# Token tiles of 512, 512, 512, 384 and 384 in place of four of 512 and one of 256

## The diff under test

Both feed-forward layers take tiles of 512, 512, 512, 384 and 384 tokens. TensorE and GpSimd loop over tiles 1 and 2 and have tiles 3 and 4 written out (before: a loop over tiles 1 to 3, and tile 4). VectorE and ScalarE have every tile written out (before: a loop over tiles 1 and 2). The places in X that finished output tiles take are listed anew: tile 2's output now takes the place of tile 1's, once that is stored.

```diff
-TILES_T = -(-TOK // NT)
-NT_LAST = TOK - (TILES_T - 1) * NT
+WIDTHS = (NT, NT, NT, 384, 384)
+TILES_T = len(WIDTHS)
+assert sum(WIDTHS) == TOK
+NT_LAST = WIDTHS[-1]
...
-    return tuple(NT if t < TILES_T - 1 else NT_LAST for t in (tile - 1, tile, tile + 1))
+    return tuple(WIDTHS[min(max(t, 0), TILES_T - 1)] for t in (tile - 1, tile, tile + 1))
+
+
+def start_of(t):
+
+    return sum(WIDTHS[:t]) if isinstance(t, int) else t * NT
...
-        return self.X3[:, k, bass.ds(t * NT, n)]
+        return self.X3[:, k, bass.ds(start_of(t), n)]
...
         tile(0, True, widths_of(0))
-        with pe.Fori(1, T - 1) as t:
+        with pe.Fori(1, T - 2) as t:
             tile(t, False, widths_of(1))
-        tile(T - 1, False, widths_of(T - 1))
+        for t in range(T - 2, T):
+            tile(t, False, widths_of(t))
...
-        with act.Fori(1, T - 2) as t:
-            tile(t, False, False, widths_of(1))
-        tile(T - 2, False, False, widths_of(T - 2))
-        tile(T - 1, False, True, widths_of(T - 1))
+        for t in range(1, T):
+            tile(t, False, t == T - 1, widths_of(t))
...
-        with dve.Fori(1, T - 2) as t:
-            tile(t, False, False, widths_of(1))
-        tile(T - 2, False, False, widths_of(T - 2))
-        tile(T - 1, False, True, widths_of(T - 1))
+        for t in range(1, T):
+            tile(t, False, t == T - 1, widths_of(t))
...
-    homes = [min(t + 1, T - 2) for t in range(T - 1)] + [T - 1]
+    homes = [1, 2, 2, 3, 4]
...
-                elif f == 1 and last:
-                    keep(t - 1, homes[T - 2], back, T - 2)
                 elif f == 1:
-                    keep(t - 1, t, back)
+                    keep(t - 1, homes[t - 1], back, t - 1 if homes[t - 1] == homes[t - 2] else 0)
```

More of the change, by code:

```diff
@@ L908, in at @@
     def at(self, t, d, n):
-        return self.X3[:, d, bass.ds(t * NT, n)]
+        return self.X3[:, d, bass.ds(start_of(t), n)]
     def wait_kept(self, eng, t, d):
@@ L1319, in _ @@
         tile(0, True, False, widths_of(0))
-        with pool.Fori(1, T - 1) as t:
+        with pool.Fori(1, T - 2) as t:
             tile(t, False, False, widths_of(1))
-        tile(T - 1, False, True, widths_of(T - 1))
+        for t in range(T - 2, T):
+            tile(t, False, t == T - 1, widths_of(t))
     ctx.close()
@@ L1363, in store @@
             sp.wait_ge(out_kept, t * KC + parts.stop)
[L1364 to L1369, removed]
+            sp.dma_start(out_t.rearrange("(k p) t -> p k t", p=P)[:, parts, bass.ds(start_of(t), n)],
+                         X3[:, parts, bass.ds(start_of(home), n)]).then_inc(out_stored, 16)
+        for t in range(T - 1):
+            store(t, homes[t], slice(0, KC), WIDTHS[t])
         store(T - 1, homes[T - 1], slice(0, KC - 1), NT_LAST)
@@ L1465, in keep @@
                 dve.wait_ge(out_ready, t * KC + (d + 1))
-                dve.tensor_copy(X3[:, d, bass.ds(home * NT, n)], acc[d][:, 0:n]).then_inc(out_kept, 1)
+                dve.tensor_copy(X3[:, d, bass.ds(start_of(home), n)], acc[d][:, 0:n]).then_inc(out_kept, 1)
         def tile(t, first, last, widths):
@@ L1523, in _ @@
         tile(0, True, NT)
-        with pool.Fori(1, T - 1) as t:
+        with pool.Fori(1, T - 2) as t:
             tile(t, False, NT)
-        tile(T - 1, False, NT_LAST)
+        for t in range(T - 2, T):
+            tile(t, False, WIDTHS[t])
     ctx.close()
```

## What the kernel has to compute

```python
attn = softmax(q @ k.T / sqrt(64) + bias)          # 4 batches, 8 heads, 576 positions
x = (attn @ v)                                      # -> 2304 tokens x 512
h = x @ w_in                                        # 512 x 2048
x = (h * cos(h)) @ w_out                            # 2048 x 512
xn = x / sqrt(mean(x * x) + 1e-6) * rms_g
g = xn @ w_gate                                     # 512 x 1536
out = (silu(g) * (xn @ w_val)) @ w_out              # 1536 x 512
```

## The kernel as it stood

| | |
|---|---|
| median of 3 runs | 1189.08 us (1187.82 to 1189.23) |
| profiled execution, its own time | 1186.7 us |
| its span in the trace | 1184.9 us |
| mean granted TensorE clock | 0.995 |
| TensorE busy | 1154.0 us, 97% of the span, 6654 matmuls |
| VectorE, ScalarE, GpSimd busy | 661.4, 478.0, 473.3 us |
| chain that ended last | TensorE 88% |

### Profiler output for the unedited kernel

One profiled execution on the slowest core, in us unless ns is written; L12 is line 12 of the kernel. 1 busy time (PEld: TensorE's weight loads), 2 busy tenths in 40 slices (PEclk: granted clock), 3 DMA queues, 4 the chain that ended last, 5 costly groups with the idle time before them and its releaser, 6 DMA issues.

```text
span 1184.9 us, 19463 instructions
## 1 busy us (share of the span) xinstructions
PE 1154.0 (97%) x6654; PEld 944.8 (80%) x6654; DVE 661.4 (56%) x1454; ACT 478.0 (40%) x955; POOL 473.3 (40%) x470
## 2 busy tenths in 40 slices
PE   5889999999999999999999999999999999999998
PEld 2377777777778888888888888888888888888898
DVE  7988888888889974674685577533200200200111
ACT  7977778777733333333333333111111111111111
POOL 0067777777765352252252253643111111111111
PEclk9989999999999999999999999999999999999999
DMA  7835425253133200000000001331100000000000
GB/s 239 281 97 153 154 96 180 82 191 101 39 91 97 71 1 1 1 0 0 0 0 0 0 27 46 89 98 36 37 1 1 36 0 0 0 35 0 0 37 18
DMA packets 46160, 69.21 MB, mean 58 GB/s; under 512 B 3840, under 2 KB 24992, under 8 KB 46112
## 3 DMA queue, kind: packets, MB, share of 16 engines
q1 hardware_dynamic: 46112, 68.61, 18.4%
HBM read 53.26 MB, written 15.34 MB: 58 GB/s over the span
## 4 chain that ended last, share of the span: by engine, by line
PE 88%; DVE 4%; issue 3%; POOL 1%; DVEq 1%; DMA 1%; ACT 1%; SPq 0%; POOLq 0%; ACTq 0%
PE banks L877 13%; PE banks L879 13%; PE banks L878 13%; PE bank L877 9%; PE bank L879 9%; PE bank L878 9%; PE banks L550 7%; PE bank L592 6%; PE bank L576 5%; PE bank L598 2%; DVE hidden L245 1%; DVEq L245 1%; PE bank L572 1%; DVE hidden_last L245 1%; DVE raw_qk L1204 0%
## 5 line engine op out<-in xcount | busy, mean ns | idle before, releaser
L877 PE MATMUL banks<-x_high,w_high_rest 128*128 128x512 f32 (+1 forms) x560 | 207.1, 370 | 1.0 <-DVE raw_qk L1216 1.0
L1512 POOL TENSOR_TENSOR product<-X,product 128x512 fp32r<-128x512 f32 (+1 forms) x60 | 70.6, 1177 | 343.1 <-ACT product L1447 343.1
L879 PE MATMUL banks<-x_high,w_low_rest 128*128 128x512 f32 (+1 forms) x560 | 206.2, 368 | 0.0
L878 PE MATMUL banks<-x_low,w_high_rest 128*128 128x512 f32 (+1 forms) x560 | 206.1, 368 | 0.0
L1492 DVE TENSOR_TENSOR X<-X,banks 128x512 f32<-128x512 f32 (+1 forms) x60 | 38.0, 633 | 291.9 <-PE banks L879 291.9
L1280 POOL TENSOR_TENSOR product<-raw_qk,product 128x512 fp32r<-128x512 f32 (+1 forms) x80 | 97.5, 1219 | 236.9 <-ACT product L1149 236.9
L877 PE MATMUL bank<-product,w_high_rest 128*128 128x512 f32 (+1 forms) x400 | 148.0, 370 | 0.8 <-POOL product L1280 0.8
L879 PE MATMUL bank<-product,w_low_rest 128*128 128x512 f32 (+1 forms) x400 | 147.7, 369 | 0.0
L878 PE MATMUL bank<-product,w_high_rest 128*128 128x512 f32 (+1 forms) x400 | 147.7, 369 | 0.0
L697 DVE CUSTOM_DVE_ANT_0 probs<-banks,bias 128x576 f32<-128x576 f32 (+1 forms) x160 | 119.5, 747 | 15.0 <-PE banks L550 7.0
L645 ACT ACTIVATE probs<-probs,by_row 128x576 f32<-128x576 f32 (+1 forms) x160 | 123.4, 771 | 10.5 <-DVE by_row L697 9.0
(11 more groups left out here) (118 smaller groups left out, 2388.5 us busy)
## 6 DMA issues: line engine op xcount, KB each, us to landing
raw_qk<-in_qk SPq DMA_DIRECT2D x30, 576.0 KB, 3.8
bias_scratch<-bias_stage SPq DMA_DIRECT2D x36, 288.0 KB, 3.3
bias<-bias_scratch SPq DMA_DIRECT2D x32, 288.0 KB, 3.3
w_raw<-in_w_out SPq DMA_DIRECT2D x28, 256.0 KB, 2.6
values<-in_v SPq DMA_DIRECT2D x16, 320.0 KB, 4.1
w_raw<-in_w_in SPq DMA_DIRECT2D x16, 256.0 KB, 2.8
out_t<-X SPq DMA_DIRECT2D x4, 1024.0 KB, 4.4
w_raw<-in_w_gate SPq DMA_DIRECT2D x12, 256.0 KB, 3.2
```

The source lines that it names most:

```text
L877: nc.tensor.matmul(out, high, x_high, start=start, stop=False)
L878: nc.tensor.matmul(out, high, x_low, start=False, stop=False)
L879: return nc.tensor.matmul(out, low, x_high, start=False, stop=stop)
L1512: pool.tensor_tensor(sl[f % 2][:, 0:n], s[:, 0:n], sh[f % 2][:, 0:n].bitcast(F32), ALU.subtract).then_inc(s_split, 1)
```

## A guess before measuring

TensorE was taken to bound both feed-forward layers. Idle time 2.5 + 0.3 + 1.0 us and clock 1.7 us give 5.6 us, 5.3 taken, against about 0.3 us at the end: 1184.1 us, 1180.8 to 1187.6 in 8 of 10 cases.

## Timing with the edit

The edit saved 0.55% of the run time.

The changed kernel takes 1181.89 us (median of 4 runs, 1181.46 to 1182.89) against 1189.15 us of the kernel before on the same chip (4 runs, 1187.82 to 1190.05). The ratio is 0.9945, 95% interval 0.9934 to 0.9957: faster by 7.3 us of the medians.

A forecast was written before the change was run, and what follows sets the result against it.

The forecast's parts named there:

- TensorE's own stream: Both feed-forward layers: a 384-token matmul takes 0.173 us, a pair 0.347 us like a 512 and a 256; nothing removed.
- The idle time: Cosine layer's 256-token tile: TensorE idle 2.52, 0.32 and 1.02 us in three windows, nearly all removable.
- the squares should then be ready in time: Cosine layer's 384-token steps: 4.2 us per step lets GpSimd's squares, awaited once for 2.8 us before, arrive in time.
- the squares' gap: Cosine layer's 256-token tile: TensorE waits once for GpSimd's squares, 2.8 us; idle 2.52 and 0.32 us in the windows.
- the end gaps: Last window read of the cosine layer's 256-token tile: TensorE idle 1.02 us with VectorE busy 9.69 of 10 us.
- two loads that each had to fit: Cosine layer's small tile: squaring and scaling 512 tokens and splitting weights beside 2.9 us of matmuls per step; 4.2 us at 384.
- The clock: After the longest gap in the cosine layer's 256-token tile: granted clock 0.83 for one 10 us window, worth about 1.7 us.
- The written-out loops: VectorE and ScalarE: a few branches replaced by more instructions, counted as nothing because these engines have slack.
- a longer last copy and store: End of the kernel: last copy and store slightly longer, a loss of about 0.3 us.
- The total: Whole kernel: 1184.1 us predicted; chances faster by over 0.2% 0.80, within 0.2% 0.15, slower 0.05.

## Looking back

### Why the prediction was right

**The main cause.** The kernel got faster because the cosine layer lost its 256-token tile, whose steps were too short for the work beside them: the cosine layer takes 406.66 us in place of 412.88 us in the profiled executions. Of these 6.22 us, 0.64 us is only moved, since its last 12 matmuls run behind the border of the stage; 5.58 us is gained. In the old tile GpSimd squares 512 tokens of the tile before while VectorE brings each piece of h through the one angle buffer. One such turn took 3.85 us, TensorE's 24 matmuls of the step 2.88 us. After four such steps TensorE had a gap of 3.12 us and ran at half clock behind it. With the squares made for 64 tokens only, and everything else as before, this tile took 45.77 us in place of 49.91 us and the kernel 1183.2 us in place of 1189.27 us (ratio 0.9955, interval 0.9939 to 0.9972). With the scaling and the weight split made small as well it took 43.39 us, the last gaps went, and the cosine layer took 406.36 us, as short as in the changed kernel although the 256-token tile was still there.

**TensorE's own stream: right.** The prediction put a 384-token matmul on the line between the two known widths, 0.173 us, and so expected nothing from the stream. It measured 173.3 ns; a pair costs 346.7 ns, the same as a 512 and a 256. That was not sure beforehand: with tiles of 448 and 320 tokens the matmuls of 448 took 202.7 ns, 2.7 ns above the line.

**The idle time: right in place, short in size, and not all of it goes.** The prediction read 3.8 us of idle time from three windows and took nearly all as gain. Beyond the step of each width, TensorE lost 5.10 us there: 3.00 us at the averaging, 1.18 and 0.92 us near the end. The third gap was not counted. After the change 1.18 us remain. The step that failed is "the squares should then be ready in time": they are not. The 384-token tile that squares a 512-token one needs 4.67 us per turn of VectorE against 4.16 us of matmuls, and TensorE still waits, a gap of 1.17 us. So the squares' gap gave 2.0 us where 2.8 us (2.5 + 0.3) were forecast, and the end gaps 1.9 us where 1.0 us was. With 1.4 us of clock for 1.7, the cosine layer's sum is 5.3 us, the very figure of the forecast; that two misses cancel is luck.

**How the squares act: half seen.** The prediction treated GpSimd's and VectorE's work as two loads that each had to fit. GpSimd's load does matter in the 256-token tile: its own work in a turn is 3.36 us, over the 2.88 us of the matmuls. But in the 384-token tile it is 3.76 us and fits in 4.16 us, as forecast, and the turn is late all the same. What grew there is VectorE's clamp (the instruction that keeps the angle in its bounds), in the one chain that TensorE waits for: 1.33 us beside GpSimd's addition of squares, 0.36 us without. In the 256-token tile it is 1.27 us, and 0.30 us with small squares. The clamp ends 0.15 us after GpSimd's addition ends in the 256-token tile and 0.21 us after it in the 384-token tile. This is how the Trainium skill has it in "SBUF — State Buffer", section "SBUF: two separate sides": VectorE in a two-port mode and GpSimd share one pair of ports, and who comes second waits for the whole instruction of the other. The traces here agree in these end times; that the clamp runs in such a mode, no run here shows. No run parts the clamp's share of the 3.12 us gap from that of GpSimd's own load.

**The end gaps: one of the loads it named, not the other.** The prediction saw VectorE busy 9.69 of 10 us in the last window that it read, and named scaling and weight split as work there. With squares and scaling both cut the tile took 45.72 us, with the squares alone 45.77 us, so the scaling cost nothing that can be seen; cutting the weight split, on GpSimd and VectorE, took off another 2.33 us and both end gaps.

**The clock: right, a little smaller.** The prediction priced the stretch at the lower clock at 1.7 us. It was 15 matmuls of 213 in place of 120 ns, 1.4 us, and none is left. It follows the gap: when the averaging was moved two steps later, the time hardly changed (ratio 0.9991, interval 0.9982 to 1.0001), a gap of 3.19 us came near the end of the tile, and the half clock came behind that one.

**The written-out loops: nothing that is clear of noise.** With the loops of ScalarE and VectorE written out and the tiles as before the ratio was 0.9992, interval 0.9982 to 1.0001, which leaves room for up to 2.1 us. The stages of the changed kernel show no gain outside the cosine layer but 0.23 us in the gated one.

**The end: mis-sized.** The prediction allowed 0.3 us for a longer last copy and store. From the last 12 matmuls to the end the kernel now takes 6.37 us, before 5.15 us: the 12 matmuls account for 0.64 us (12 x 53.3 ns), which the stage before has less, the last copy and store for the other 0.58 us. The start, up to the cosine layer, took 0.53 us more in the profiled execution, which nobody forecast.

**The total.** Forecast were 5.0 us; the spans of the profiled executions differ by 4.7 us, the medians by 7.3 us. The kernel before was profiled in one of its short executions, 1186.7 us against a median of 1189.15 us. Part of the rest goes with TensorE's clock: of 28 other executions of the kernel before, the 14 with a mean granted clock of 0.993 or 0.994 took 1189.5 us on average, the 14 with 0.995 to 0.997 took 1188.2 us; three of the four of the changed kernel had 0.999. That this is the stretch behind the gap, and makes up the rest, is only argued: with the loops written out and the tiles as before, one profiled execution took 1189.14 us, and 1.5 us of the 2.4 us more lay in the 256-token tile, with a granted clock of 0.66 in place of 0.83 behind the gap, and 0.9 us ahead of the cosine layer. No execution of 1189 us of the kernel before itself was profiled.

### What to carry to other kernels

When the last tile is a small remainder, look at what else is tied to the length of its steps: here work of a full tile had to pass beside matmuls of half a tile, and evening out the last two tiles gave 0.55% with the same matmuls at the same cost. A wait that moves when its consumer is moved is a late chain, so compare the period of the producer's loop with the period of the matmuls before choosing what to edit. Measure a matmul of the new width before counting on it: 384 tokens lay on the line between 256 and 512, 448 tokens 2.7 ns above it. Compare such kernels stage by stage from the starts of TensorE's instructions, since single spans differed by up to 1.5 us ahead of the part under study, and look which matmuls cross a stage's border.

### What the runs showed of the hardware that was not expected

- A matmul of this stream costs its tokens at 2.4 GHz plus 13.3 ns at four of the five widths tried: 120.0 ns (256 tokens), 146.7 ns (320), 173.3 ns (384), 226.7 ns (512). At 448 tokens it is 202.7 ns, 16 ns more than its tokens. The Trainium skill, "TensorE: Matmul & The Clock Gate", section "Back-to-back issue gap", has for a lone matmul at the higher clock N / 2.4 + 2.5 ns; worked out from it, an estimate of 162.5 ns for 384. The measurement decides: 11 ns more.
- A VectorE instruction of 0.30 us took 1.27 us beside a GpSimd addition of 1.48 us on other data, and one of 0.36 us took 1.33 us beside an addition of 1.61 us. They end 0.15 and 0.21 us after the addition.
- In the profiled executions gaps of 3.12 and 3.19 us between TensorE's starts were followed by half clock (1.2 of 2.4 GHz), gaps of 1.17, 1.66 and 1.72 us were not. How long the half clock lasted behind the same gap of 3.12 us differed between two executions: 0.83 and 0.66 granted in the 10 us window around it, so 3.4 and 6.8 us. In executions that were not profiled the lower clock can have come at other places: of the kernel with tiles of 448 and 320 tokens three of six had a mean clock of 0.995 to 0.997, the profiled one 0.998.
